# A decay ring, a relu in place of the halvings, one log step per chunk on VectorE, and turns rounded by ScalarE in a linear-attention stage

**Profiler page.** How to read it: one execution, slowest core, us unless ns; L and a number is a source line. 1 busy time by engine, 2 the same in 40 slices (tenths; PEclk the granted TensorE clock), 3 DMA queues, 4 the chain that set the end, 5 groups by cost and what they waited for, 6 DMA issues and landing times.

```text
span 877.7 us, 15041 instructions
## 1 busy us (share of the span) xinstructions
PE 744.6 (85%) x5483; PEld 554.5 (63%) x5483; DVE 466.8 (53%) x1248; ACT 320.2 (36%) x589; POOL 216.0 (25%) x280
## 2 busy tenths in 40 slices
PE   0086988899984279999999999999869999999997
PEld 0075978888883245555565655566536788877885
DVE  6979999999945746555464646463303500000000
ACT  7889898987611011111112121112111222222221
POOL 0345564745251010201111111112612210000000
PEclk9999899888986569997999999999969999999999
DMA  8294966868451313222140505063332899988991
GB/s 284 61 275 99 274 154 219 189 214 215 118 138 28 116 57 111 89 75 97 33 166 28 171 28 171 28 243 127 124 104 80 307 362 372 322 310 301 326 325 59
DMA packets 93100, 149.24 MB, mean 170 GB/s; under 512 B 21781, under 2 KB 70577, under 8 KB 92272
## 3 DMA queue, kind: packets, MB, share of 16 engines
q1 hardware_dynamic: 65584, 116.12, 39.8%
q0 software_dynamic: 11328, 23.80, 9.4%
q10 hardware_dynamic: 16128, 8.52, 3.5%
HBM read 112.58 MB, written 19.93 MB: 151 GB/s over the span
## 4 chain that ended last, share of the span: by engine, by line
PE 64%; DVE 12%; issue 6%; DMA 5%; SPq 5%; ACT 5%; another core or an unknown queue 1%; POOL 1%; ACTq 0%; DVEq 0%; POOLq 0%
PE bank L975 15%; PE bank L988 14%; PE bank L1093 9%; PE bank L1102 9%; PE bank L927 6%; SPq L282 5%; DMA arena<-in_a_im 3%; PE bank L860 2%; PE bank L1012 2%; DMA arena<-sorted 2%; PE bank L964 1%; DVE arena L1178 1%; DMA arena<-arena 1%; PE bank L1001 1%; DVE arena L1193 1%
## 5 line engine op out<-in xcount | busy, mean ns | idle before, releaser
L975 PE MATMUL bank<-arena 128*128 128x384 f32 x384 | 145.7, 514 | 0.0
L988 PE MATMUL bank<-arena 128*128 128x384 f32 x384 | 142.1, 505 | 0.0
L860 PE MATMUL bank<-arena 96*128 96x224 f32 (+1 forms) x384 | 89.5, 397 | 16.6 <-ACT arena L611 9.6
L1093 PEld LDWEIGHTS bank<-arena 128*128 128x128 f32 x816 | 94.1, 192 | 5.4 <-ACT arena L767 0.9
L1093 PE MATMUL bank<-arena 128*128 128x128 f32 x816 | 94.7, 275 | 0.7 <-ACT arena L767 0.7
L1102 PE MATMUL bank<-arena 128*128 128x384 f32 x272 | 93.4, 486 | 0.0
L860 PEld LDWEIGHTS bank<-arena 96*128 96x128 f32 x384 | 79.9, 228 | 21.0 <-issue 14.7
L409 POOL DMA_DIRECT2D arena<-arena x129 | 72.0, 569 | 81.9 <-DVE arena L1218 76.5
L988 PEld LDWEIGHTS bank<-arena 128*128 128x128 f32 x384 | 69.1, 193 | 34.7
L975 PEld LDWEIGHTS bank<-arena 128*128 128x128 f32 x384 | 68.6, 194 | 35.1 <-issue 3.0
L1671 DVE SCALAR_TENSOR_TENSOR arena<-bank,arena 128x384 f32<-128x384 f32 x17 | 10.5, 616 | 148.9 <-PE bank L1102 148.9
(11 more groups left out here) (266 smaller groups left out, 1160.9 us busy)
## 6 DMA issues: line engine op xcount, KB each, us to landing
arena<-in_moe_w SPq DMA_DIRECT2D x50, 1536.0 KB, 7.7
arena<-arena POOLq DMA_DIRECT2D x47, 144.0 KB, 3.6
arena<-arena SPq DMA_DIRECT2D x46, 144.0 KB, 3.7
arena<-in_v SPq DMA_DIRECT2D x6, 1024.0 KB, 10.0
arena<-in_a_re SPq DMA_DIRECT2D x12, 384.0 KB, 4.3
arena<-in_a_im SPq DMA_DIRECT2D x12, 384.0 KB, 4.9
arena<-in_q SPq DMA_DIRECT2D x12, 384.0 KB, 6.6
arena<-in_k SPq DMA_DIRECT2D x12, 384.0 KB, 7.4
```

The source lines that it names most:

```text
L860: mm = pe.matmul(bank[i][:, to:to + width], keys[p][0:SD, j * KW + e * P:j * KW + (e + 1) * P], queries[p][0:SD, from_:from_ + width], sta ...
L975: mm = pe.matmul(pP[f % 2][:, 0:CAP], w1_sb[p][:, kt * FF + f * P:kt * FF + (f + 1) * P], xeT[p][:, kt * CAP:(kt + 1) * CAP], start=(kt == ...
L988: mm = pe.matmul((pY, pKV)[m % 2][:, 0:DM], hT[p][:, f * CAP + t * P:f * CAP + (t + 1) * P], w2_sb[p][:, f * DM:(f + 1) * DM], start=(f == ...
L1093: mm = pe.matmul(slot_hidden[f % 4][:, 0:P], w1_sb[p][:, kt * FF + f * P:kt * FF + (f + 1) * P], xeT[p][:, kt * P:(kt + 1) * P], start=(kt ...
```

**Timings so far.**

| | before |
| --- | --- |
| median of 3 runs | 859.66 us (857.15 to 862.06) |
| the profiled execution | span 877.7 us |
| VectorE busy, 0 to 240 us | 220.40 us |
| ScalarE busy, 0 to 240 us | 201.03 us |
| TensorE busy, 0 to 240 us | 168.85 us |
| GpSimd busy, 0 to 240 us | 110.39 us |
| granted TensorE clock, 0 to 240 us, of full speed | 0.93 |

**Computes.**

```python
mag = np.sqrt(a_re * a_re + a_im * a_im)
scale = np.minimum(mag, 0.999) / (mag + 1e-06)
a_re_n, a_im_n = (a_re * scale, a_im * scale)
for t in range(S):
    ar, ai = (a_re_n[:, :, t, :, None], a_im_n[:, :, t, :, None])
    new_re = ar * S_re - ai * S_im
    new_im = ar * S_im + ai * S_re
    kv = np.einsum('bhd,bhe->bhde', k[:, :, t], v[:, :, t])
    S_re, S_im = (new_re + kv, new_im)
    y[:, :, t] = np.einsum('bhd,bhde->bhe', q[:, :, t], S_re)
...
x = _moe_ref(x=x, **moe_kwargs)
return _moe2_ref(x=x, **moe2_kwargs)
```

**Patch.**

- Decays go through a ring of three half-chunk buffers (`re_of`, `im_of`) in place of two. The first half of chunk n + 2 is loaded before the packs of chunk n, the second half after them as before; the semaphores are one per chunk parity and half.
- `t1` is gone: im squared goes to `en` (to `keys[1]` for chunk 1), the inverse and its correction are made in `mg`. So squares also wait for the packs that read `en`, and the Exp that writes `en` waits for GpSimd's sum of squares.
- VectorE's min(0.5 log, cap) (`halves_`) is replaced by ScalarE's relu(cap - 0.5 log); the correction's Ln takes a scale and bias to suit, and the scan of the levels subtracts. Inverses, corrections and decays preload one table set that has Exp and Ln.
- The log step of the second half of each chunk goes from GpSimd to VectorE, ahead of the phases.
- The scan now sums angles; ScalarE's copy by 1/2π, which stood before the scan, stands behind it and writes int32, which rounds. VectorE's rounding is gone, and both scans stand ahead of both reductions.

```diff
             return piece if dt == F32 else piece.bitcast(dt)
 
         RUN = P + 2
-        are, aim, qn, kn, t1, mg, ep, en, sn = (at(W) for _ in range(9))
+        are, aim, spare, qn, kn, mg, ep, en, sn = (at(W) for _ in range(9))
         t2, t3, cs = (at(TILES * RUN) for _ in range(3))
         queries, keys = [at(PAIRS * QW) for _ in range(2)], [at(PAIRS * KW) for _ in range(2)]
         vn = [at(B * H * HD) for _ in range(2)]
...
         decay = [at(H * B) for _ in range(2)]
         at_end = at(TILES)
         gate = at(HALF // P * RUN, BF16)
+        turns = sn.bitcast(I32)
 
         off[0] = 0
         w1_sb = [at(KT * FF) for _ in range(2)]
...
         def half(t, g):
             return t[:, g * HALF:(g + 1) * HALF]
 
+        def re_of(n, g):
+            return (half(are, 0), half(are, 1), half(spare, 0))[(2 * n + g) % 3]
+
+        def im_of(n, g):
+            return (half(aim, 0), half(aim, 1), half(spare, 1))[(2 * n + g) % 3]
+
+        def tiles_of(piece):
+            return piece.rearrange("p (j t) -> p j t", t=P)
+
         def by_tile(t, g):
             return half(t, g).rearrange("p (j t) -> p j t", t=P)
...
 
         def in_run(t, g):
             return by_run(t, g)[:, :, 2:RUN]
+
+        def im_squared(n):
+            return keys[1] if n == 1 else en
 
         def pair(b, i):
...
         def _(sp):
             def load_decays(n, g):
                 cols = slice(g * HALF, (g + 1) * HALF)
-                if n >= 1:
-                    sp.wait_ge(ev("ratio_parts"), 2 * (2 * (n - 1) + g + 1))
-                sp.dma_start(half(are, g), a_re[n, :, cols]).then_inc(ev(f"decays_in{g}"), 16)
-                sp.dma_start(half(aim, g), a_im[n, :, cols]).then_inc(ev(f"decays_in{g}"), 16)
+                arrived = ev(f"decays_in{n % 2}{g}")
+                if 2 * n + g >= 3:
+                    sp.wait_ge(ev("ratio_parts"), 2 * (2 * n + g - 2))
+                sp.dma_start(re_of(n, g), a_re[n, :, cols]).then_inc(arrived, 16)
+                sp.dma_start(im_of(n, g), a_im[n, :, cols]).then_inc(arrived, 16)
 
             def load_qk(n, g):
                 cols = slice(g * HALF, (g + 1) * HALF)
...
                     for dst, src in blocks_of(n, g, a):
                         sp.dma_start(dst, src).then_inc(ev(f"packed{g}"), 16)
                     if g == 1 and a == 2 and n + 2 < NC:
-                        for one in range(2):
-                            load_decays(n + 2, one)
+                        load_decays(n + 2, 1)
 
             for g in range(2):
                 load_decays(0, g)
...
                              sk2[kt * P:(kt + 1) * P].rearrange("(p a) -> p a", a=1)).then_inc(ev("gates_in"), 16)
             for g in range(2):
                 load_decays(1, g)
+            load_decays(2, 0)
             for n in range(NC):
                 for g in range(2):
                     pack(n, g)
...
                     for g in range(2):
                         load_qk(n + 1, g)
                     load_v(n + 1)
+                if n + 3 < NC:
+                    load_decays(n + 3, 0)
             sp.wait_ge(ev("tables"), 1)
             sp.dma_start(sorted2[E * REGION:E * REGION + P, :], padrow[:, :]).then_inc(ev("slots_padded"), 16)
...
             def magnitude(n, g):
                 pool.wait_ge(ev("squared"), 2 * (2 * (n - 1) + g + 1))
                 pool.wait_ge(ev("carried"), 2 * (n - 1) + g + 1)
-                pool.tensor_tensor(half(mg, g), half(mg, g), half(t1, g), ALU.add).then_inc(ev("mag2"), 1)
+                pool.tensor_tensor(half(mg, g), half(mg, g), half(im_squared(n), g), ALU.add).then_inc(ev("mag2"), 1)
 
             def log_steps(n, g):
 
                 pool.wait_ge(ev("tangent"), 2 * n + 2)
-                pool.wait_ge(ev("halved"), 2 * n + g + 1)
+                pool.wait_ge(ev("shortfall"), 2 * n + g + 1)
                 pool.wait_ge(ev("corrections"), 2 * n + g + 1)
-                pool.tensor_tensor(in_run(t2, g), in_run(t2, g), by_tile(t1, g), ALU.subtract).then_inc(ev("log_steps"), 1)
+                pool.tensor_tensor(in_run(t2, g), in_run(t2, g), by_tile(mg, g), ALU.add).then_inc(ev(f"log_steps{g}"), 1)
 
             def pack_sines(n, g, a):
...
                     for a in (1, 3):
                         pack_sines(n, g, a)
                 if n + 1 < NC:
-                    for g in range(2):
-                        log_steps(n + 1, g)
+                    log_steps(n + 1, 0)
 
             link(pool.memset(onesb[:, :], 1.0))
             link(pool.memset(ustrict[:, :], 1.0))
...
             def squares(n):
 
                 for g in range(2):
-                    act.wait_ge(ev(f"decays_in{g}"), 32 * (n + 1))
-                    act.wait_ge(ev("halved"), 2 * (n - 1) + g + 1)
-                    act.wait_ge(ev("log_steps"), 2 * (n - 1) + g + 1)
-                    act.activation(half(mg, g), half(are, g), ACT.Square).then_inc(ev("squared"), 1)
-                    act.activation(half(t1, g), half(aim, g), ACT.Square).then_inc(ev("squared"), 1)
+                    act.wait_ge(ev(f"decays_in{n % 2}{g}"), 32 * (n // 2 + 1))
+                    act.wait_ge(ev(f"log_steps{g}"), n)
+                    if n >= 2:
+                        act.wait_ge(ev(f"packed{g}"), PACKS * (n - 1))
+                    act.activation(half(mg, g), re_of(n, g), ACT.Square).then_inc(ev("squared"), 1)
+                    act.activation(half(im_squared(n), g), im_of(n, g), ACT.Square).then_inc(ev("squared"), 1)
                     yield
 
             def log_res(n):
 
-                for g in range(2):
-                    act.wait_ge(ev(f"decays_in{g}"), 32 * (n + 1))
+                act.preload_act_table_set("natural_log")
+                for g in range(2):
+                    act.wait_ge(ev(f"decays_in{n % 2}{g}"), 32 * (n // 2 + 1))
                     if n >= 1:
                         act.wait_ge(ev("carried"), 2 * (n - 1) + g + 1)
-                    act.activation(in_run(t3, g), by_tile(are, g), ACT.Ln).then_inc(ev("log_re"), 1)
+                    act.activation(in_run(t3, g), tiles_of(re_of(n, g)), ACT.Ln).then_inc(ev("log_re"), 1)
                     yield
 
             def log_mags(n):
...
 
             def inverses(n):
 
+                act.preload_act_table_set("natural_log_exp_and_others")
                 for g in range(2):
                     act.wait_ge(ev("log_re"), 2 * n + g + 1)
                     act.activation(in_run(t3, g), in_run(t3, g), ACT.Exp, scale=-1.0).then_inc(ev("recips"), 1)
                     yield
                 for g in range(2):
                     act.wait_ge(ev("log_mag"), 2 * n + g + 1)
-                    act.activation(half(t1, g), half(mg, g), ACT.Exp, scale=-0.5).then_inc(ev("inverted"), 1)
+                    if n == 0:
+                        act.wait_ge(ev("runs_cleared"), 2)
+                    act.activation(in_run(t2, g), by_tile(mg, g), ACT.Relu, scale=-0.5, bias=cap_log[:, 0:1])\
+                       .then_inc(ev("shortfall"), 1)
+                    act.activation(half(mg, g), half(mg, g), ACT.Exp, scale=-0.5).then_inc(ev("inverted"), 1)
                     yield
 
             def corrections(n):
 
                 for g in range(2):
                     act.wait_ge(ev("inverted"), 2 * n + g + 1)
-                    act.activation(half(t1, g), half(t1, g), ACT.Ln, scale=1e-6, bias=1.0).then_inc(ev("corrections"), 1)
+                    act.activation(half(mg, g), half(mg, g), ACT.Ln, scale=1e-6 / 0.999, bias=cap_inverse[:, 0:1]).then_inc(ev("corrections"), 1)
                     if g == 1:
                         act.preload_act_table_set("trig_and_small")
                     yield
...
                 for g in range(2):
                     act.wait_ge(ev("tangent"), 2 * n + g + 1)
                     act.activation(in_run(cs, g), in_run(cs, g), ACT.Arctan, scale=-1.0).then_inc(ev("angles"), 1)
-                    act.wait_ge(ev("angles"), 2 * n + g + 1)
-                    act.activation(in_run(cs, g), in_run(cs, g), ACT.Copy, scale=1.0 / TWO_PI).then_inc(ev("in_turns"), 1)
+                    yield
+
+            def rounds(n):
+
+                for g in range(2):
+                    act.wait_ge(ev("scanned"), 2 * n + g + 1)
+                    act.activation(by_tile(turns, g), in_run(t3, g), ACT.Copy, scale=1.0 / TWO_PI).then_inc(ev("rounded"), 1)
+                    yield
+
+            def rounds_and_squares(n):
+
+                for _ in zip(rounds(n), squares(n + 1)):
                     yield
 
             def waves(n):
...
 
             def decays(n):
 
+                act.preload_act_table_set("natural_log_exp_and_others")
                 for g in range(2):
                     act.wait_ge(ev("levels"), 2 * n + g + 1)
                     if n >= 1:
                         act.wait_ge(ev(f"packed{g}"), PACKS * n)
                     act.activation(by_tile(ep, g), in_run(t2, g), ACT.Exp).then_inc(ev("decayed"), 1)
```

(91 more changed lines are left out.)

**Outcome.** About level: a run takes 0.41% less time than it did.

| | before | after |
| --- | --- | --- |
| median of 22 runs each | 857.35 us (853.6 to 865.8) | 853.86 us (849.33 to 860.31) |
| ratio after / before | | 0.9959, 95% interval 0.9939 to 0.9979 |
| span of the profiled execution | 877.7 us | 851.6 us |
| first product of the last chunk starts | 230.15 us | 227.46 us |
| last logits of the attention stage | 270.37 us | 266.72 us |

The change gains 0.41%, about 3.5 us; 6 us were forecast. The two profiled spans differ by 26 us, and most of that is not the change. All that follows is read in the attention stage, which ends with the last logits, at about 270 us.

A forecast was written before the change was run, and what follows sets the result against it. The prediction took VectorE to bound the attention stage most, with a software pipeline loop closing in each chunk. Its terms, 4 + 2.5 + 0.8 - 1.3, gave 6 us less: 853.5 us, range 848.5 to 859.5.

The forecast's parts named there:

- the early load of the first half of a chunk's decays: Attention stage, decay loads: the second half's a_im lands 1 to 2 us earlier, ScalarE's waiting mostly goes; 3 to 5 us.
- the 2.5 + 0.8 us for VectorE's shorter work: VectorE's shorter work gives 2 to 3 us in the last chunks, and 0.8 us from smaller gaps in the middle chunks.
- the 1.4 us per chunk: VectorE in each chunk: loses two roundings and two halvings, gains one log step; about 1.4 us less.
- only move behind the scan: ScalarE's turn copies change place only; with two relus gained and one table load lost, ScalarE has about 0.4 us more per chunk.
- The term at the start: First chunk: ScalarE rounds and squares before the waves, which delays the first packs by about 1.3 us.
- faster by over 0.5%: Whole kernel: the outcome that the time falls by more than 0.5%, chance 0.60.
- the case that had 0.30: Whole kernel: the outcome that the time stays within 0.5%, chance 0.30.
- The rival: VectorE's reduction waits for ScalarE's rounding, the growing exponential for GpSimd's sum; 2 us per chunk, about 865 us; slower: 0.10.

**Why the prediction was right, and where its sum was not.**

**The main cause is the early load of the first half of a chunk's decays, which the forecast had named as the largest term.** It is the load that the ring of three buffers makes possible. Before, the decay loads stood behind the packing copies in SyncE's queue, and ScalarE's squares waited for them 8.4 us in six places, with the key copies, TensorE's rows and the next packs behind them. Afterwards the squares wait for no DMA. With that load alone put back behind the packs, and all else of the change kept, the kernel took 859.88 us, a ratio of 1.0036 (1.0008 to 1.0063) to the kernel before, against 0.9959 (0.9939 to 0.9979) for the whole change. The difference of 0.77% is 6.6 us, and by the two intervals some 4 to 9. The forecast gave it 3 to 5. Its mechanism is in the trace too: the last of the loads behind the packs lands 1.4 to 3.1 us sooner after the first is issued; 1 to 2 us were forecast. Not all of the waiting went by the ring, though. With the load late the squares waited only 2.8 us, since behind the moved rounding they come later; with the load early and the turns as before they waited 0.9 us.

**The step that failed is the 2.5 + 0.8 us for VectorE's shorter work.** The forecast took VectorE as the bound, since it was busy 153 of 165 us, and counted the 1.4 us per chunk that it is relieved of as time gained. VectorE did get lighter, 225.3 us of work in the stage in place of 232.3. But with the early load put back it also had 225.3 us, and the kernel took 0.36% (0.08 to 0.63%) longer than before, some 3 us. For the change without the early load the forecast's terms give 2.5 + 0.8 - 1.3 = 2 us less. With the turns back on VectorE alone the kernel took 852.03 us, ratio 0.9951 (0.9919 to 0.9984), though VectorE had 1.7 us more to do; with the second log step back on GpSimd as well it took 850.54 us, ratio 0.9926 (0.9895 to 0.9957). So no gain of those two parts is seen; by the medians they cost 0.3%, though that interval overlaps the whole change's. Two things are seen in the trace:

- The forecast held that ScalarE's copies "only move behind the scan". They moved into its chain. ScalarE now waits 12.8 us in seven places for VectorE's scan, and the squares and the waves stand behind the rounding. In a middle chunk (the fifth) the way from the scan's start to the first decaying Exp is 14.13 us, and 12.65 with the turns and the log step as before; VectorE then waits for that Exp (5.2 us in five places, 0.9 in the kernel before). It was 14.09 in that chunk of the kernel before, where the squares waited for the DMA: on this stretch the moved rounding took back what the ring had freed. On the other stretch, from that Exp to the next scan, the changed kernel takes 24.1 us, the one with the turns and log step as before 25.3; the whole periods are 38.2 and 37.9 us.
- VectorE did not get the whole 1.4 us per chunk. The carry of one half takes 1.67 us in place of 0.17 in four chunks, until GpSimd's sum of squares ends, which is 6 us of busy time in all. It is due to the new order, both scans ahead of both reductions; half by half the carry took 0.17 us every time. (Against it, VectorE's state updates took 3 us less in all.) What the long carries cost the kernel by themselves stays open, since the other instruction that was tried for the carry was held just as long.

**The term at the start was right.** 1.3 us later was forecast; the first product came 1.5 us later (34.67 against 33.17), and 0.9 to 1.9 us later in three other kernels whose ScalarE rounds and squares in the same order there. 1.1 us of it went when the turns were put back, and all of it with the squares ahead of the rounding (33.08).

**The sum.** 4 + 2.5 + 0.8 - 1.3 = 6 us was forecast, 3.5 measured. Set against the runs it is 6.6 us from the early load, less about 3 us for all the rest, the start included. The time lies in the stated range of 848.5 to 859.5, but that it came so near, 853.5 us forecast and 853.86 measured, is luck: the 6 us were taken off 859.66, the median of three runs, where 22 runs give 857.35, so that a start 2.3 us too high made up for a gain 2.5 us too large. And "faster by over 0.5%", which had the chance of 0.60, did not come about; 0.41% lies in the case that had 0.30. What the relu in place of the halvings is worth by itself was not tried. Whether the early load was worth more than the forecast's 4 us is within the noise. If it was, a short wait that grows in this loop is the likely reason, and TensorE's clock has a part in it: with the load late, one DMA wait of 2.19 us was followed by a granted clock of 0.54 from 144 to 158 us, 16 score matmuls in 6.31 us in place of 3.27, and a chunk that took 41.6 us in place of 37.8. Why the clock fell just there was not tested, and how much of the 6.6 us is wait and how much is clock is not separated.

**The rival** (VectorE waits for ScalarE's rounding, the growing Exp for GpSimd's sum, 865 us) did not come about. VectorE waited for the rounding 0.4 us in all. The Exp's wait on GpSimd's sum shows in no line. That the rounding's move would cost time was right, but by another wait: ScalarE's for VectorE's scan.

**What to carry to other kernels.**

In a software pipeline over several engines, busy shares of 87 to 93% on two of them do not make either the bound; look for the DMA wait that closes the loop, and free it first. Here removing it was worth 6.6 us, and 7 us less work on the busiest engine was worth nothing without it. Before a step is moved to an idler engine, ask what it must wait for there and what stands behind it in that engine's fixed order. If it comes behind a producer that is itself late, try independent work ahead of it: with the squares ahead of the rounding ScalarE's wait for the scan fell from 11.7 to 3.7 us, though the gain in time (851.62 against 853.86 us) is within the noise. Small differences (under 3 us here) can't be read from the end of one profile; compare starts chunk by chunk, with the granted clock beside them.

**What the runs showed of the hardware.**

**A tiny VectorE instruction can take as long as a GpSimd one.** In the changed kernel a 128x6 tensor_scalar took 0.17 us eight times and 1.67 us four times. VectorE and GpSimd in one of those places:

```profile
105.02 0.95 DVE L1225 SCALAR_TENSOR_TENSOR arena<-arena 128x768 f32<-128x768 f32 x1
106.00 1.67 DVE L1228 TENSOR_SCALAR arena<-arena 128x6 f32<-128x6 f32 x1
107.59 0.54 DVE L1335 TENSOR_TENSOR arena<-arena 96x384 f32<-96x384 f32 x1
```

```profile
105.25 2.39 POOL L413 TENSOR_TENSOR arena<-arena 128x768 f32<-128x768 f32 x1 [10.05 <-ACT arena L540]
107.82 5.30 POOL L413 TENSOR_TENSOR arena<-arena 128x768 f32<-128x768 f32 x1 [0.18 <-DVE arena L1228]
```

The sum that is issued while VectorE's reduction runs takes 2.39 us, where 1.82 was the shortest in the kernel before; it ends 1.67 us after that reduction ends (105.97 us). The next one, beside two scans of 3.44 us together, takes 5.30, as it did in the kernel before (5.33). The carry in turn ends with the sum (107.67 and 107.64 us). Each waits for the other's whole instruction, and the waiting is shown as busy time, with no releaser. A scalar_tensor_tensor with two SBUF inputs in place of the tensor_scalar was held as long (1.68 us). Where the carry was due outside the sum it took 0.17 us, whatever the instruction. And in the kernel before a VectorE state update of 0.55 us took 2.02 at 133.53 us, beside GpSimd's log steps. The Trainium skill, "SBUF — State Buffer", "Who interferes with whom", says as much: a VectorE instruction in a two-port mode, or with two SBUF inputs beside a GpSimd one that reads SBUF, contends for a shared port pair, and the other one blocks fully. The trace agrees.

**TensorE's clock moves in this stage whatever the variant.** In every profile the granted clock was at the lower level, 1.2 GHz, for several stretches of some 3 to 14 us within the attention stage, at places that moved with the kernel: in the changed kernel around 87 to 97 and 230 to 240 us, in the one with the early load put back 145 to 158, with the squares first 151 to 164. What brings it down here is not shown: in the changed kernel TensorE idled 1.82 us three times for the key copies, and the clock fell behind one of them and kept its level behind the other two. The Trainium skill, "TensorE: Matmul & The Clock Gate", "HAM oscillation — how this bites in real kernels", tells of a matmul kernel whose waits for data bring the clock down again and again. Low stretches that come back are seen here too; that waits bring them is not settled by these runs, and the two places that kept the clock show that a single short wait need not.
